# Channel mix: down product with a 512-column matmul, and two banks of partial sums that VectorE adds

**Profile.** One profiled execution on the slowest core, in us unless ns is written; L12 is line 12 of the kernel. 1 busy time (PEld: TensorE's weight loads), 2 busy tenths in 40 slices (PEclk: granted clock), 3 DMA queues, 4 the chain that ended last, 5 costly groups with the idle time before them and its releaser, 6 DMA issues.

```text
span 1517.9 us, 29460 instructions
## 1 busy us (share of the span) xinstructions
PE 1466.5 (97%) x10894; PEld 1399.5 (92%) x10894; DVE 997.6 (66%) x1717; ACT 874.9 (58%) x1658; POOL 249.7 (16%) x225
## 2 busy tenths in 40 slices
PE   6998989999999999999999879999999999999998
PEld 6887889999999999999999878999999998999998
DVE  4776786766666666666666456667576757667574
ACT  2565475656666655666656455556464656556563
POOL 2155535712311111111111100000000000000000
PEclk9999999999999999999999989999999999999999
DMA  8334457886666566665666111010111101010100
GB/s 244 76 100 129 142 194 257 283 308 236 219 233 228 206 215 210 231 226 212 214 210 231 44 37 56 29 55 28 54 29 33 50 28 55 28 55 28 55 14 28
DMA packets 64339, 201.47 MB, mean 133 GB/s; under 512 B 14246, under 2 KB 40725, under 8 KB 55576
## 3 DMA queue, kind: packets, MB, share of 16 engines
q1 hardware_dynamic: 54392, 175.42, 34.7%
q0 software_dynamic: 9888, 25.28, 4.5%
HBM read 160.44 MB, written 42.06 MB: 133 GB/s over the span
## 4 chain that ended last, share of the span: by engine, by line
PE 90%; DVE 3%; DMA 2%; ACT 1%; issue 1%; POOL 1%; SPq 1%; POOLq 0%; DVEq 0%; ACTq 0%
PE ps L570 77%; PE ps L596 4%; PE ps L630 3%; PE ps L697 1%; PE ps L578 1%; PE ps L619 1%; PE ps L620 1%; POOL rows L1254 1%; DMA we_raw<-w_e 1%; DVE we L1076 0%; SPq L486 0%; DMA tau_b<-tau 0%; DVE k2f L1211 0%; ACT square L786 0%; DMA moe<-yo,ids 0%
## 5 line engine op out<-in xcount | busy, mean ns | idle before, releaser
L570 PE MATMUL ps<-we,ht 128*128 128x256 f32 x2640 | 332.0, 284 | 2.0 <-DVE ht L1146 2.0
L570 PE MATMUL ps<-xgt,we 128*128 128x256 f32 x2640 | 322.9, 282 | 4.6 <-DVE we L1076 3.8
L570 PEld LDWEIGHTS ps<-we,ht 128*128 128x128 f32 x2640 | 321.3, 189 | 2.8 <-DVE ht L1146 2.6
L570 PEld LDWEIGHTS ps<-xgt,we 128*128 128x128 f32 x2640 | 317.5, 189 | 5.3 <-issue 4.2
L570 PE MATMUL ps<-w_split,k_split 128*128 128x256 f32 x2304 | 280.5, 283 | 0.2 <-DVE k_split L1204 0.2
L570 PEld LDWEIGHTS ps<-w_split,k_split 128*128 128x128 f32 x2304 | 278.2, 192 | 0.4 <-DVE k_split L1204 0.4
L1076 DVE TENSOR_TENSOR we<-we_raw,we 128x1024 fp32r<-128x1024 f32 x220 | 263.4, 1218 | 17.1 <-ACT we L767 17.1
L570 PE MATMUL ps<-x_split,w_split 128*128 128x512 f32 x1152 | 268.0, 392 | 6.1 <-DVE x_split L1199 6.1
L1146 DVE SCALAR_TENSOR_TENSOR ht<-ps,ht 128x512 fp32r<-128x512 f32 x220 | 146.3, 686 | 193.6 <-ACT ht L825 193.5
L570 PEld LDWEIGHTS ps<-x_split,w_split 128*128 128x128 f32 x1152 | 216.1, 189 | 50.6 <-DVE x_split L1199 6.5
L899 ACT ACTIVATE relu<-ps 128x512 f32<-128x512 f32 x192 | 115.0, 599 | 214.6 <-PE ps L570 214.6
(11 more groups left out here) (134 smaller groups left out, 1261.7 us busy)
## 6 DMA issues: line engine op xcount, KB each, us to landing
we_raw<-w_e SPq DMA_DIRECT2D x55, 2048.0 KB
xg<-rows SPq DMA_DIRECT2D x55, 258.0 KB, 2.6
xin<-x SPq DMA_DIRECT2D x16, 768.0 KB, 5.9
xm<-moe SPq DMA_DIRECT2D x24, 512.0 KB, 3.8
out<-yc SPq DMA_DIRECT2D x24, 512.0 KB, 3.2
rows<-tailc SPq DMA_DIRECT2D x9, 258.0 KB, 2.8
moe<-yo,ids POOLq DMA_INDIRECT x110
f<-c_f SPq DMA_DIRECT2D x1, 1664.0 KB, 16.6
```

What stands on the lines that cost most here:

```text
L570: ins = mm(o, a(i), b_(k), start=first_ and n == 0, stop=last_ and n == 2)
```

**Timings so far.**

| what | value |
|---|---|
| median of 3 runs | 1519.2 us (1518.64 to 1524.45) |
| profiled execution, its own time | 1519.68 us |
| its span in the trace | 1517.9 us |
| TensorE busy over the span | 1466.5 us, 97% |
| VectorE busy over the span | 997.6 us, 66% |
| ScalarE busy over the span | 874.9 us, 58% |
| down product: `ps<-w_split,k_split` | 2304 matmuls of 128x256, 280.5 us |
| granted clock, mean of the execution | 0.988 |

**Computes.**

```python
def _moe2_ref(x, mu_k, mu_r, w_k, w_v, w_r):      # x: 4 x 3072 x 256, w_k: 256 x 1024, w_v: 1024 x 256
    x_prev = ...                                  # x moved by one position in the sequence
    xk = mu_k * x + (1.0 - mu_k) * x_prev
    xr = mu_r * x + (1.0 - mu_r) * x_prev
    k = np.maximum(xk @ w_k, 0.0)
    v = k * k @ w_v
    r = 1.0 / (1.0 + np.exp(-(xr @ w_r)))
    return (r * v).astype(np.float32)
```

**Patch.** The high part of the squared hidden values is multiplied by the high and the low part of the weights in one matmul of 512 columns, which fills a whole bank with two halves; the low part by the high weights is added to the first half. So each group of 128 positions takes a bank, and the four groups alternate between two banks. VectorE adds the two halves of a bank with a `tensor_reduce` into a buffer of its own (`vsum`), and this frees the bank: group j may start when the sum of group j - 2 is done. The product with the sigmoid is now four operations of 256 columns, two groups behind the sums; the wait for the sigmoid stands before the first of them. ScalarE's wait for the down product of the tile before counts four signals per tile. The sums stand in VectorE's program behind `tile_v` of the next tile, where the single multiplication stood.

```diff
+        vsum = [[part(f"vsum{n}{m}", [D]) for m in range(J)] for n in range(2)]
...
+        wv2 = w_split[:, :, DC * F:DC * F + FC * D].rearrange("p k (c d) -> p k c d", c=FC)
...
                 pe.wait_ge(c_kl, (t + 1) * FC)
-                wait(pe, c_y, t)
                 for j in range(J):
+                    wait(pe, c_vs, t * J + (j - 1))
+                    bank = ps[:, 6 + j % 2, :]
                     for f in range(FC):
-                        last = mm3(ps[:, 6 + j // 2, (j % 2) * D:(j % 2 + 1) * D],
-                                   lambda i: k_split[:, i, f, j * P:(j + 1) * P],
-                                   lambda k: wv[k][:, f, :], f == 0, f == FC - 1)
-                last.then_inc(c_v, 1)
+                        mm(bank.rearrange("p (k d) -> p k d", k=2), k_split[:, 0, f, j * P:(j + 1) * P], wv2[:, :, f, :],
+                           start=(f == 0), stop=False)
+                        last = mm(bank[:, 0:D], k_split[:, 1, f, j * P:(j + 1) * P], wv[0][:, f, :],
+                                  start=False, stop=(f == FC - 1))
+                    last.then_inc(c_v, 1)
...
                 if f == 0:
-                    wait(act, c_v, t)
+                    wait(act, c_v, t * J)
...
                 low_k(t, FC - 1)
                 if not isinstance(t, int) or t + 1 < NT:
                     tile_v(t + 1, 1 - s)
-                dve.wait_ge(c_v, t + 1)
-                dve.wait_ge(c_sig, t + 1)
-                wait(dve, c_out[s], t // 2 * 16)
-                v.tensor_tensor(yc[s].rearrange("p (n j) d -> p n (j d)", n=2), ps[:, 6:8, :],
-                                sig.rearrange("p (n j) d -> p n (j d)", n=2), ALU.mult).then_inc(c_y, 1)
+                def gated(j):
+                    if j == 0:
+                        dve.wait_ge(c_sig, t + 1)
+                        wait(dve, c_out[s], t // 2 * 16)
+                    dve.wait_ge(c_vs, t * J + (j + 1))
+                    return v.tensor_tensor(yc[s][:, j, :], vsum[s][j], sig[:, j, :], ALU.mult)
+
+                for j in range(J):
+                    dve.wait_ge(c_v, t * J + (j + 1))
+                    v.tensor_reduce(vsum[s][j], ps[:, 6 + j % 2, :].rearrange("p (k d) -> p d k", k=2), AX.X, ALU.add
+                                    ).then_inc(c_vs, 1)
+                    if j >= 2:
+                        gated(j - 2)
+                gated(J - 2)
+                gated(J - 1).then_inc(c_y, 1)
```

More of the change, by code:

```diff
@@ L351, in fft_moe_channel_mix @@
         c_sig = sem("c_sig")
+        c_vs = sem("c_vs")
         c_y = sem("c_y")
```

**Outcome.** Change in run time: +2.3%.

| kernel | median | range |
|---|---|---|
| before | 1520.35 us | 1518.64 to 1524.45, 8 runs |
| changed | 1556.62 us | 1553.10 to 1559.19, 8 runs |

The ratio is 1.0233, with a 95% interval of 1.0218 to 1.0247: the changed kernel is slower by 36 us. Its profiled execution took 1557.49 us, with a span of 1555.7 us and a mean granted clock of 0.985.

A forecast was written before the change was run, and what follows sets the result against it. TensorE was taken to bound the channel mix. Stand less matmul gain, 1.9 - 0.4 = 1.5 us per tile, 23 times, made 34.5 us; the last tile saves 0.4 and pays about 0.7 us: 1553 us, range 1545 to 1560.

The forecast's parts named there:

- TensorE sets the pace: Channel mix: TensorE's groups follow one another without a gap, and a tile takes 26.19 us.
- VectorE's idle time doesn't help: Channel mix: VectorE waits 5.26 us per tile, but comes to the sum only after the next tile's preparation, ending at 1220.58.
- step from the trace of before to the time of the stand: Down product, third group: bank free at about 1221.3, two groups through at 1219.54, so TensorE stands about 1.75 us.
- the signal and the filling of the pipeline: Down product, third group: restarting TensorE after the wait adds 0.1 to 0.2 us.
- The gain of the wide matmul: Down product: each triple of matmuls goes from 360 to 347.5 ns, 0.40 us per tile, 9.6 us in all.
- a longer end on VectorE: Last tile: VectorE's end is longer by about 0.7 us.

**Why the prediction was right.**

**The main cause.** The changed kernel is slower because TensorE stands still inside the down product, 23 times, for a PSUM bank that VectorE frees late. The down product's groups alternate between two banks, and the sum that frees the first bank stands in VectorE's program behind the preparation of the next tile. In the trace of the changed kernel TensorE starts the down product of one tile at 1208.03 us and is through two groups at about 1213.7, VectorE ends the preparation at 1214.6, the sum takes 0.69 us, and the third group starts at 1215.28. TensorE was idle for 33.1 us in 23 such waits. Three kernels show that this is the cause. With four banks, the waits that these need, and all else as in the change, the kernel took 1515.6 us instead of 1556.6. With two banks and only the first sum moved ahead of the last 2.4 us of the preparation it took 1517.8 us. With the bank scheme alone, without fused matmuls and without sums, it took 1556.4 us.

**That TensorE sets the pace, and that VectorE's idle time doesn't help, held.** VectorE was busy 66% of the span before and waited over 5 us per tile for the down product. This free time lay behind the preparation; the bank was wanted before its end. VectorE works in the order of its program, so an operation whose data was ready at about 1211 ran at 1214.55. The Trainium skill says as much (page "PSUM — Partial Sum Buffer", section "Engine vs sequencer instructions": the queues of ScalarE, VectorE and GpSimd are strict FIFO, first in, first out), and the traces agree: in none of the five did a sum or a product with the sigmoid overtake a preparation that stood ahead of it.

**The step from the trace of before to the time of the stand held.** The prediction took the end of the preparation, said that it hangs on the up product and the transposes and not on the down product, added a sum as long as a PSUM read of 512 columns (0.69 us), and put the freed bank 7.3 us after the start of the down product. Measured: the third group starts 1215.28 - 1208.03 = 7.25 us after it, and a `tensor_reduce` of 0.687 us in the mean. The stand was forecast at 1.9 us with the restart; it is 1.7 us: the third group starts 1.6 us after the pairs of the first two are through (1208.03 + 5.65 = 1213.68), and its first pair takes 0.45 instead of 0.35 us. The 0.1 to 0.2 us in the forecast for the signal and the filling of the pipeline had no row behind them; measured are 0.04 us from the end of the sum to the start of the matmul and the 0.10 us of the first pair. One thing is finer than the prediction had it: the transposes are over at 1204.28 + 1.04 = 1205.32, but the preparation starts only at 1207.32, when VectorE is through with the last low parts of the squared values (until 1207.41). So VectorE's own work on the up product's result sets the start of the preparation, in the kernel before too (1211.27, 1213.26 and 1213.34), and it is part of the chain that ends in the wait for the bank.

**The gain of the wide matmul was sized too large.** The prediction priced a pair of one 512-column and one 256-column matmul at 227.5 + 120 = 347.5 ns, against 360 ns for three of 256, which is 0.40 us per tile. Where no stand came before it, with four banks, 32 pairs took 11.31 us, 353.4 ns each; the gain is 11.52 - 11.31 = 0.21 us per tile. Only behind the stand did the pairs run at 347 ns (1215.73 to 1220.94 for 15 of them). Why a pair costs 6 ns more in the steady stream isn't settled. The error is small here because the two terms that were off, the stand and the gain, 0.2 us each, nearly cancel, which is luck: net 1.5 us per tile forecast, 27.63 - 26.19 = 1.44 us measured. (That this net is the same number as the idle time of one stand, 33.1 / 23 = 1.44 us, is chance: the one is the stand less the gain, the other counts from the modelled end of a matmul.)

**The sum.** Over the mix alone, 677.21 - 642.96 = 34.25 us: 23 x 1.44 = 33.1, less 0.2 for the last tile, 0.45 for a longer end on VectorE (5.09 us from the start of the last sum to the end of the span, against 4.64 us from the start of the single multiplication), and 0.86 for the first up product, which took 14.01 instead of 13.15 us. This last term is not the change's: the mean granted clock over that product was 0.78 in the changed kernel and 0.84 in the kernel before, and the same product took 14.02 us with four banks, 12.77 with the first sum early and 12.96 with the bank scheme alone. The forecast for the same was 34.8.

The median, 1556.6, lies 3.6 us above the forecast of 1553, and little of that is the mechanism's. The prediction's own sum is 1519.2 + 34.8 = 1554.0, so 1.0 us was lost in rounding down; the kernel before has a median of 1520.35 over 8 runs instead of 1519.2 over 3; and the medians are 36.3 us apart instead of 34.8, 1.5 us more, which is less than the half width of the interval (about 2 us). The two profiled spans are 37.8 us apart, of which 3.55 us lie before the mix, in code that wasn't changed.

**The wait for the sigmoid had no effect.** The change moved it from before the multiplication to behind the third sum of halves. The sigmoid is done at 1213.27 + 1.02 = 1214.29, and VectorE comes to the first sum at 1214.55 and to the first product at 1218.97. The wait is over before VectorE reaches it in either place. This is read from the trace; no kernel was run with the wait put back alone.

**What the change is worth without its stand.** Compared with the kernel before, four banks gave a ratio of 0.9961 and the earlier sum 0.9964: the mix took 638.90 and 637.57 us instead of 642.96. Without the first up product, whose time went with the clock, that is 4.9 and 5.0 us, and 24 tiles at 0.21 us are 5.0. The wide matmul is a gain of 5 us that a wait of 1.4 us per tile buried.

**What to carry to other kernels.**

When a change lets a producer run through fewer buffers than a stage has pieces, write down the time at which the producer wants the first buffer back and the time at which the consumer's program order comes to it; the consumer's busy share, 66% here, doesn't tell it. A release belongs in the consumer's program at the place where its data is ready, even in the middle of other work: one `tensor_reduce` of 0.69 us moved ahead of 2.4 us of preparation brought back 39 us. Banks that an earlier product of the same tile has left free do the same.

**What the runs showed of the hardware that was not expected.**

- A matmul of 512 columns followed by one of 256 costs 353.4 ns in a steady stream, more than the sum of their own paces (227.5 and 120 ns) by 6 ns. Behind a stand of 1.6 us the next pairs ran at 347 ns.
- The Trainium skill advises to rotate independent groups through different banks, so that emptying one overlaps the matmuls of the next, and adds that larger matmuls are more efficient (page "Perfetto Trace Analysis", section "Matmuls"). Both are in this change. The second agrees with the runs, by 0.21 us per tile. The rotation overlapped only once the sum's place in VectorE's program allowed it: 27.63 us per tile with it behind the preparation, 25.96 us with the first sum inside it.
- The start of the channel mix, behind code that is the same in all five kernels, varied from 872.50 to 881.03 us. In the first 60 us the mean granted clock was 0.97 in the two that came to it first (872.50 and 874.94) and 0.91 in the three others. The full clock is the 2.4 GHz level, so part of that stretch ran at 1.2 GHz. Whether this is the whole of the difference isn't shown. Differences of less than some 8 us between two single profiles are better read from the stage that was changed than from the spans.
